# Top-k attention with a dense layer: the last 64 keys of two tiles turned together, mixed tiles in pairs, even scores copied later

### What is the reference?

```python
scores = (q @ k^T) / 8                               # 576 x 576 for each head
kth = the 32nd largest score of each row
attn = softmax(where(scores >= kth, scores, -1e9))   # 32 keys per row are left
x = attn @ v                                         # then (2304, 512), heads side by side
x = ((x @ w_a) * (x @ w_b)) @ w_out                  # 512 -> 1536 -> 512
logits = x @ w_gate; e = argmax(logits)              # one of 8 experts for each row
out = softmax(logits)[e] * relu(x @ w1[e]) @ w2[e]   # 512 -> 1024 -> 512
```

### Which lines change?

The score buffer becomes one stretch of six times 576 columns, without zeros between tiles. An even tile keeps its keys in order; an odd tile is stored with its last 64 keys first. So the last 64 keys of an even tile and of the odd tile behind it stand side by side and are turned as one window, with the odd tile: four windows for an even tile, five for an odd one. The values of those 64 keys are loaded twice, once on the upper and once on the lower partitions, with zeros in the other half. The odd tile's score halves are 256 and 320 keys, and its scores are copied by two instructions. The mixed tiles of two units now stand next to each other (last of one unit, first of the next); the product of the first waits a slot for the second. ScalarE copies the scores of even tiles behind the threshold step and the turned copy of the slot, those of odd tiles at its start as before. The waits on `o_copied` count the spreads issued so far.

```diff
-        score = sb1("score", [P, RING, KT * P])
+        score = sb1("score", [P, RING * S])
-        vsb = sb1("vsb", [P, 2, KT, 2 * D])
+        vsb = sb1("vsb", [P, 2, KT + 1, 2 * D])
...
+            if unit >= PAIRS:
+                tiles = [MIXED] + tiles if unit % 2 else tiles + [MIXED]
...
+        def shared_later(m):
+            return TILE[m] == MIXED and m % 2 == 0
+        def products_at(g, s):
+            found = [stage(g, s, LAG_V), stage(g, s, LAG_V + 1)]
+            return [x for x, late in zip(found[::-1], (True, False)) if last_of(x) and shared_later(x[1]) == late]
...
+        def tile_scores(m):
+            at = m % RING * S
+            return score[:, at:at + S]
+        def turn_windows(m):
+            at = m % RING * S
+            first = [] if m % 2 == 0 else [at - REST]
+            at += REST if m % 2 else 0
+            return [score[:, x:x + P] for x in first + [at + i * P for i in range(MAIN)]]
+        def halves(m):
+            return (slice(0, CH), slice(CH, S)) if m % 2 == 0 else (slice(0, 2 * P), slice(2 * P, S))
...
                     sp.dma_start(vsb[0:REST, j, MAIN, a * D:(a + 1) * D], head[MAIN * P:S, :]).then_inc(v_in[j], 16)
+                    sp.dma_start(vsb[REST:P, j, KT, a * D:(a + 1) * D], head[MAIN * P:S, :]).then_inc(v_in[j], 16)
...
+            def copy_scores(got):
+                if not got:
+                    return
+                _, m, n = got
+                act.wait_ge(scores_done, n + 1)
+                if n >= RING:
+                    act.wait_ge(p_turned, n - RING + 2 - m % 2)
+                dst = tile_scores(m)
+                if m % 2:
+                    act.copy(dst[:, REST:S].rearrange("p (a c) -> p a c", a=2), sB[:, :, 0:2 * P])
+                    act.copy(dst[:, 0:REST], sB[:, 1, 2 * P:2 * P + REST]).then_inc(scores_copied, 1)
+                else:
+                    act.copy(dst.rearrange("p (a c) -> p a c", a=2), sB[:, :, 0:CH]).then_inc(scores_copied, 1)
...
-                    got = stage(g, s, 0)
-                    if got:
-                        _, m, n = got
-                        act.wait_ge(scores_done, n + 1)
-                        if n >= RING:
-                            act.wait_ge(p_turned, n - RING + 1)
-                        act.copy(score[:, m % RING, 0:S].rearrange("p (a c) -> p a c", a=2),
-                                 sB[:, :, 0:CH]).then_inc(scores_copied, 1)
+                    if s % 2:
+                        copy_scores(stage(g, s, 0))
...
-                        act.copy(pT[:, m % 2, :], tB[:, 0:KT * P]).then_inc(p_copied, 1)
+                        cols = len(turn_windows(m)) * P
+                        act.copy(pT[:, m % 2, 0:cols], tB[:, 0:cols]).then_inc(p_copied, 1)
+                    if s % 2 == 0:
+                        copy_scores(stage(g, s, 0))
...
-                                if mixed:
-                                    c = i * P + a * REST
-                                    at = pT[:, m % 2, c:c + REST]
-                                else:
-                                    at = pT[:, (m - 1 + a) % 2, i * P:(i + 1) * P]
-                                ins = pe.matmul(oB[d, out_at:out_at + (REST if mixed else P)], vsb[:, j, i, d], at,
+                                even = m % 2 == 0 if mixed else a == 0
+                                window = (1, 0) if i == MAIN else (0, i) if even else (1, i + 1)
+                                c = window[1] * P + (a * REST if mixed else 0)
+                                at = pT[:, window[0], c:c + (REST if mixed else P)]
+                                chunk = i if i < MAIN else MAIN if even else KT
+                                ins = pe.matmul(oB[d, out_at:out_at + (REST if mixed else P)], vsb[:, j, chunk, d], at,
...
-                        for i in range(KT):
-                            ins = pe.transpose(tB[:, i * P:(i + 1) * P], score[:, m % RING, i * P:(i + 1) * P],
-                                               ident[:, :])
+                        for i, window in enumerate(turn_windows(m)):
+                            ins = pe.transpose(tB[:, i * P:(i + 1) * P], window, ident[:, :])
```

More of the change, by code:

```diff
@@ L314, in program @@
         UNIT, TILE, BEGIN = [], [], []
+        MIXED = 2 * MAIN
         for unit in range(UNITS):
             BEGIN.append(len(UNIT))
-            tiles = range(HEADS_FIRST) if unit < PAIRS else range(HEADS_FIRST, HEADS_FIRST + HEADS_REST)
+            tiles = list(range(HEADS_FIRST)) if unit < PAIRS else list(range(HEADS_FIRST, HEADS_FIRST + HEADS_REST - 1))
+            if unit >= PAIRS:
+                tiles = [MIXED] + tiles if unit % 2 else tiles + [MIXED]
             UNIT += [unit] * len(tiles)
             TILE += tiles
-        MIXED = 2 * MAIN
         LAST = [m for m in range(SLOTS) if TILE[m] % 2 or TILE[m] == MIXED]
@@ L421, in spread_at @@
                 if got:
-                    soon = (got[1] + 2) % SLOTS not in LAST or got[1] == SLOTS - 1
+                    soon = got[1] == SLOTS - 1 or shared_later(got[1] + 1)
                     if soon == (lag == LAG_V + 1):
@@ L661, in mask @@
                 pool.wait_ge(under_done, n + 1)
-                pool.tensor_tensor(score[:, m % RING, 0:S], score[:, m % RING, 0:S], under[:, :],
+                pool.tensor_tensor(tile_scores(m), tile_scores(m), under[:, :],
                                    ALU.subtract).then_inc(masked, 1)
@@ L811, in _ @@
                 dve.memset(q_low[ROWS[1 - a], :, cols].bitcast(F32), 0.0).then_inc(dve_init, 1)
-            dve.memset(score[:, :, S:KT * P], 0.0).then_inc(dve_init, 1)
+            dve.memset(vsb[0:REST, :, KT, :], 0.0).then_inc(dve_init, 1)
             dve.memset(vsb[REST:P, :, MAIN, :], 0.0).then_inc(dve_init, 1)
@@ L841, in search @@
                 base = n // 2 * (2 * (TOP_K // 8) - 1)
-                src = score[:, r, 0:S] if i == 0 else work[:, u, :]
+                src = tile_scores(m) if i == 0 else work[:, u, :]
                 best8 = top[:, u, 8 * i:8 * i + 8]
@@ L1124, in batch @@
                             act.wait_ge(masked, n)
-                        act.activation(under[:, :], score[:, m % RING, 0:S], ACT.Relu,
+                        act.activation(under[:, :], tile_scores(m), ACT.Relu,
                                        bias=edge[:, m % RING:m % RING + 1], scale=-STEEP).then_inc(under_done, 1)
@@ L1165, in batch @@
                         a = 0 if TILE[m] == MIXED else TILE[m] % 2
-                        act.activation(score[:, m % RING, 0:S], score[:, m % RING, 0:S], ACT.Exp,
+                        act.activation(tile_scores(m), tile_scores(m), ACT.Exp,
                                        bias=negm[:, m % RING:m % RING + 1], scale=SCALE,
@@ L1325, in dense @@
                     ins.then_inc(mlp_done, 1)
+            spreads = [0]
             def batch(g):
@@ L1343, in batch @@
                             heads = list(enumerate(MIX_AT))
-                        for c in range(2):
+                        for c, cols in enumerate(halves(m)):
                             n = 0
@@ L1347, in batch @@
                                 for a, at in heads:
-                                    ins = pe.matmul(sB[:, c, 0:CH], qx[:, group, at],
-                                                    keys[:, u % PAIRS, a, c * CH:(c + 1) * CH],
+                                    ins = pe.matmul(sB[:, c, 0:cols.stop - cols.start], qx[:, group, at],
+                                                    keys[:, u % PAIRS, a, cols],
                                                     start=n == 0, stop=n == 2 * len(heads) - 1)
@@ L1352, in batch @@
                         ins.then_inc(scores_done, 1)
-                    got = last_of(stage(g, s, LAG_V))
-                    if got:
-                        hf, m, n = got
+                    for hf, m, n in products_at(g, s):
                         turn, j = turn_no(hf, m), UNIT[m] % 2
@@ L1359, in batch @@
                         mixed = TILE[m] == MIXED
[L1360 to L1364, removed]
+                        if UNIT[m] not in [UNIT[x] for x in LAST if x < m]:
+                            pe.wait_ge(v_in[j], 96 * ((hf * UNITS + UNIT[m]) // 2 + 1))
+                        pe.wait_ge(p_copied, n + (2 if shared_later(m) else 1))
+                        if spreads[0]:
+                            pe.wait_ge(o_copied, spreads[0])
                         for i in range(KT):
@@ L1382, in batch @@
                         at = (turn - 1) % 2 * 2 * P + P
-                        if m == SLOTS - 1:
-                            pe.wait_ge(o_copied, turn - 1)
+                        if spreads[0]:
+                            pe.wait_ge(o_copied, spreads[0])
+                        spreads[0] += 1
                         if mixed:
```

### What did one profiled run look like?

One profiled execution on the slowest core, in us unless ns is written; L12 is line 12 of the kernel. 1 busy time (PEld: TensorE's weight loads), 2 busy tenths in 40 slices (PEclk: granted clock), 3 DMA queues, 4 the chain that ended last, 5 costly groups with the idle time before them and its releaser, 6 DMA issues.

```text
span 1258.5 us, 23865 instructions
## 1 busy us (share of the span) xinstructions
PE 1180.3 (94%) x8168; PEld 1050.9 (84%) x8168; DVE 909.9 (72%) x1998; ACT 746.3 (59%) x1579; POOL 679.3 (54%) x714
## 2 busy tenths in 40 slices
PE   4666899999999999999999999999999999998998
PEld 2555789999799899889999979989877888887886
DVE  7999999999899998998999989600652553335500
ACT  5877788766788777777777667622113343433342
POOL 3766765544556545555654444521115766676833
PEclk9877899999999999999999999999979999999999
DMA  5321212311331321131131131052245145554100
GB/s 135 79 79 51 74 25 59 105 33 25 79 92 29 99 61 28 46 102 39 48 105 33 26 91 53 6 161 91 61 169 184 49 147 181 178 179 153 49 10 12
DMA packets 151284, 101.44 MB, mean 81 GB/s; under 512 B 81597, under 2 KB 130749, under 8 KB 151168
## 3 DMA queue, kind: packets, MB, share of 16 engines
q1 hardware_dynamic: 143664, 83.71, 22.9%
q0 software_dynamic: 4000, 11.28, 2.5%
q10 hardware_dynamic: 3504, 4.93, 1.1%
HBM read 90.46 MB, written 11.27 MB: 81 GB/s over the span
## 4 chain that ended last, share of the span: by engine, by line
PE 84%; DVE 12%; issue 1%; ACT 1%; POOL 0%; DMA 0%; POOLq 0%; SPq 0%; ACTq 0%; DVEq 0%
PE mB L1296 23%; PE mB L1309 15%; PE sB L1528 7%; PE mB L1528 7%; PE oB L1373 6%; PE sB L1348 6%; PE tB L1408 5%; DVE top L850 5%; DVE work L862 4%; PE mB L1533 3%; PE sB L1533 3%; PE tB L1568 2%; PE oB L1393 1%; PE mB L1319 1%; PE tB L1250 1%
## 5 line engine op out<-in xcount | busy, mean ns | idle before, releaser
L850 DVE MAX8 top<-work 128x8 f32<-128x576 f32 x432 | 304.3, 746 | 0.0
L662 POOL TENSOR_TENSOR score<-score,under 128x576 f32<-128x576 f32 x144 | 185.3, 1287 | 153.6 <-ACT under L1125 151.2
L1296 PE MATMUL mB<-x_hi,w_hi 128*128 128x256 f32 (+1 forms) x768 | 236.0, 307 | 4.8 <-POOL x_lo L703 2.5
L1296 PE MATMUL mB<-x_hi,w_lo 128*128 128x256 f32 (+1 forms) x768 | 228.5, 297 | 0.0
L1296 PE MATMUL mB<-x_lo,w_hi 128*128 128x256 f32 (+1 forms) x768 | 228.4, 297 | 0.0
L862 DVE MATCH_REPLACE8 work<-top,work 128x576 f32<-128x576 f32 x288 | 211.9, 744 | 0.0
L1309 PE MATMUL mB<-hT,wo 128*128 128x256 f32 (+1 forms) x768 | 195.2, 406 | 0.0
L1309 PEld LDWEIGHTS mB<-hT,wo 128*128 128x128 f32 x768 | 142.0, 190 | 35.1
L895 DVE CAST e_hi<-e_raw 128x4096 fp32r<-128x4096 f32 x16 | 47.9, 2992 | 162.9 <-SPq L635 115.3
L1296 PEld LDWEIGHTS mB<-x_hi,w_hi 128*128 128x128 f32 x768 | 147.0, 191 | 5.2 <-issue 2.7
L1296 PEld LDWEIGHTS mB<-x_lo,w_hi 128*128 128x128 f32 x768 | 147.2, 192 | 0.0
(11 more groups left out here) (181 smaller groups left out, 2419.5 us busy)
## 6 DMA issues: line engine op xcount, KB each, us to landing
e_raw<-in_moe_w_dram SPq DMA_DIRECT2D x16, 2048.0 KB, 12.4
wo<-in_moe_w_out_dram SPq DMA_DIRECT2D x32, 768.0 KB, 4.8
vsb<-in_v_dram SPq DMA_DIRECT2D x64, 128.0 KB, 2.5
qraw<-in_q_dram SPq DMA_DIRECT2D x63, 64.0 KB, 2.1
kraw<-in_k_dram SPq DMA_DIRECT2D x31, 128.0 KB, 2.5
rows_dram<-yrow ACTq DMA_DIRECT2D x15, 256.0 KB, 2.0
hT<-in_moe_w_a_dram SPq DMA_DIRECT2D x12, 256.0 KB, 3.2
hT<-in_moe_w_b_dram SPq DMA_DIRECT2D x12, 256.0 KB, 2.9
```

Of the source, the lines that this page charges most:

```text
L662: pool.tensor_tensor(score[:, m % RING, 0:S], score[:, m % RING, 0:S], under[:, :], ALU.subtract).then_inc(masked, 1)
L850: ins = dve.max(best8, src)
L1296: ins = pe.matmul(bank[:, 0:size], ww[:, w, kk, at], x[:, kk, 0:size], start=n == 0, stop=n == 3 * KD - 1)
```

### What were the times without the change?

| | before |
|---|---|
| median of three runs | 1259.23 us (1258.39 to 1263.57) |
| the profiled execution | 1260.39 us, span 1258.5 us |
| granted TensorE clock, mean | 0.971 |
| busy: TensorE (PE) | 1180.3 us, 94% |
| busy: weight loads (PEld) | 1050.9 us, 84% |
| busy: VectorE (DVE) | 909.9 us, 72% |
| busy: ScalarE (ACT) | 746.3 us, 59% |
| busy: GpSimd (POOL) | 679.3 us, 54% |
| chain that ended last | PE 84%, DVE 12%, issue 1%, ACT 1% |

### What was predicted before the run?

The prediction took VectorE's search to bound the kernel until about 160 us, then TensorE. Saved transposes, 6.5 us, less 0.5 for VectorE, gave 1259.2 - 6.0 = 1253.2 us, range 1249.5 to 1257.5.

### What happened to the run time?

The kernel needs nearly the same time, 0.36% less.

The changed kernel took 1257.15 us (median of 12 runs, 1254.87 to 1260.08) beside 1262.34 us for the kernel before on the same chip (12 runs, 1258.39 to 1264.29). The ratio, formed over all the runs and not from the two medians (these lie 5.2 us apart), is 0.9964, 95% interval 0.9953 to 0.9975: a gain of 0.36%, that is 4.5 us (3.2 to 5.9) of 1262.34.

A forecast was written before the change was run, and what follows sets the result against it.

The forecast's parts named there:

- What bounds the kernel: Whole kernel: the top-32 search on VectorE sets the pace until about 160 us, the chain through TensorE from then on.
- VectorE's nearness: From 150 to 300 us VectorE is busy 146.71 of 150 us, so half a microsecond of the gain is taken off.
- The saved transposes: TensorE-bound stretch: one transpose fewer in each of 59 tile pairs, at 0.11 us each, saves 6.5 us.
- Everything else on TensorE stays: TensorE: apart from the removed transposes, its work keeps its number and width; no cost was put on it.
- No wait from the late copy: Even tiles' scores reach VectorE one to two microseconds later and free the score bank later; no wait expected.
- strongest way to a slower kernel: ScalarE's reordered copies delay TensorE or VectorE 0.2 us in about 60 pairs: 12 us, 1265 us; no separate chance given.
- The sum: Whole kernel: 1259.2 us less a gain of 6.0 us gives 1253.2 us, in a range of 1249.5 to 1257.5.

The follow-up runs named there:

- four windows alone: Kernel before, with the fifth transpose of even tiles left out from tile 6 on (stale weights for their last 64 keys): 1256.63 us, ratio 0.9955.
- the changed kernel without its new wait: Changed kernel, with GpSimd widening the reciprocals of a batch's last tile ahead of the query subtractions: 1256.25 us, ratio 0.9957 to the kernel before.

### Why was the forecast nearly right, and where it failed?

- **What bounds the kernel: right.** The forecast had the search on VectorE in front until about 160 us, TensorE from then on. In the changed kernel TensorE was busy 149.09 of the 150 us from 450 to 600, VectorE 138.28. The half microsecond taken off for VectorE's nearness does not show: of 3.96 us due in two batches, four windows alone saved 3.72 and the changed kernel without its new wait 3.91.
- **The saved transposes: right.** It priced a 128x128 transpose at 0.11 us (a group of five takes 0.55 us of the chain) and the total at 6.5 us. Dropping the fifth transpose of even tiles alone, in the kernel before, gave a ratio of 0.9955 (0.9942 to 0.9968), 5.7 us; between two tiles two batches apart in its trace it saved 3.72 us where 36 x 0.11 = 3.96. The Trainium skill, TensorE: Matmul & The Clock Gate, Part 4: PE-mode transpose, gives about 275 ns for a 128x128 bf16 transpose in one kernel's context; the mean record here, in float32, is 287 ns long. By that length 59 transposes would be an estimated 59 x 0.275 = 16 us. The run shows 5.7: in the trace five transposes, each with a record of 287 ns in the mean, take 0.55 us together, so they overlap, and the step from one to the next counts.
- **"Everything else on TensorE stays": the step that failed.** The forecast put TensorE's other work at no change, in number and width, and gave no term for new waits. It followed the operands and not what each product now waits for. With the mixed tiles (the last 64 queries of two heads) in pairs, the last tile of a batch is a plain one. Before the reciprocals of its softmax sums are spread on TensorE, GpSimd must widen them, and it does that behind two subtractions for the next queries; a mixed tile was spread without it. TensorE waited 2.9 us there, in three waits of up to 1.25 us, that the kernel before did not have. With GpSimd widening that tile's reciprocals ahead of the subtractions the waits vanished, and two batches took 401.28 us, not 403.10 (kernel before: 405.19). From tile 36 to the last one, with all three waits, it was 596.38 us instead of 599.22. This term of 2.9 us was missing from the sum.
- **No wait from the late copy: right by time, not quite by the trace.** The forecast expected VectorE and TensorE not to wait for the even tiles' scores. In the kernel before with only the copy moved the ratio was 0.9992 (0.9981 to 1.0004). Its trace has about 0.4 us more in one slot of each of two batches, so the copy is not free everywhere; in the changed kernel without its new wait no such loss is left over in the sum of two batches. The forecast's strongest way to a slower kernel, 12 us lost to that copy, did not come. What it did not see is why the copy has to be late: put back at the start of the slot in the changed kernel it must wait for the transposes of the slot, and the kernel took 1266.93 us, ratio 1.0041 (1.0026 to 1.0056), 9.3 of its 10 us lost before the scores of tile 36, a quarter of the way through the tiles.
- **The sum.** 6.5 less 0.5 us for VectorE's nearness gave a gain of 6.0 us. With the missing term it is 6.5 - 2.9 = 3.6 us, or 3.1 with the half microsecond; measured were 4.5 us, interval 3.2 to 5.9. The traces, from tile 36 to the last, show a gain of 2.9 us (602.12 to 599.22), and the spans of the two profiled executions lie 3.3 us apart (1258.5 and 1255.2), so 1.2 to 1.6 us of the measured 4.5 are not found there. The interval's lower end of 3.2 comes near; where the rest lies, no run tells. The missing term is why the forecast of 6.0 lies above the interval; that it comes as near to 4.5 as it does is in part luck, since the gain found in the slots is half of it. The time forecast, 1253.2 us, was 4 us below the 1257.15 measured; three of these come from the base, which was 1259.23 in three runs and 1262.34 in twelve (and 1260.99 in the 25 beside the experiments), so that the ratio, not the time, tells how good the sum was.

The main cause of the measured outcome: TensorE turns one window in ten less, worth 5.7 us alone, and pays about 2.9 us of it back in three waits for GpSimd at the batch turns. Not settled is the rest. By time alone the kernel that widens the reciprocals first (0.9957, 0.9942 to 0.9972) cannot be told from the changed one, and its fuller gain is shown by one trace of each only. In the profiled execution of the changed kernel VectorE was busy 2.4 us less between 50 and 100 us, in one wait of 2.4 us for an exponential by ScalarE; the kernel that widens first shows the same wait with 1.4 us, the kernel before with only the copy moved one of 0.2 us. So two executions of the new layout have it. Whether the two-part copies, the tighter order behind the transposes or the scatter of single executions makes it stays open, and so does what it costs.

### What carries over to other kernels?

Price a removed TensorE instruction by its step in the chain and not by the length of its record. When tiles change places, list for each tile that gets a new place which engine prepares its last small operand and what stands ahead of that in the engine's order; a copy of 0.3 us behind two subtractions of 0.73 us cost about 1 us each time, though GpSimd was busy only 54% of the span. Compare slot starts over whole batches between traces: it showed a difference of 1.8 us in two batches, 2.8 in all, that the timed intervals could not separate.

### What did the runs show that was not expected?

The search-bound first batch is close to being bound by the ring of hand-overs too. VectorE is busy 99.65 of 100 us there in the kernel before. With the even tiles' scores copied at the start of the slot in the changed kernel, ScalarE waited for the slot's transposes before that copy, 21.9 us in all between 20 and 190 us. That took VectorE to 93.92 and cost about 10 us, though ScalarE was busy only 74.39 of 100 us. In this stretch the granted clock lay between its two levels in the mean, 0.69 in that run and 0.74 in the kernel before. Where the changed kernel's chain has five transposes with 1.31 and 1.08 us, the granted clock was 0.50, and where it has them with 0.56, later, it was 1.00:

```profile
59.37 1.31 PE tB L1450 x5
...
71.08 1.08 PE tB L1450 x5
...
226.36 0.56 PE tB L1450 x5
```

So a wait on these transposes is longer there than at the same place later. A gain from saved transposes does not show there: with four windows alone the scores of tile 36 began at 195.28 us, in the kernel before at 193.59, in one trace of each.
